# Decay-weighted attention scores inside a chunk: quarters of 32 keys in place of levels 8, 16, 32 and 64

### Which function is being tuned?

```python
def _attn_ref(q, k, v, a_re, a_im):
    mag = np.sqrt(a_re * a_re + a_im * a_im)
    scale = np.minimum(mag, 0.999) / (mag + 1e-06)
    a_re_n, a_im_n = (a_re * scale, a_im * scale)
    for t in range(S):
        new_re = ar * S_re - ai * S_im          # ar, ai: the gates of step t
        new_im = ar * S_im + ai * S_re
        S_re, S_im = (new_re + k[t] x v[t], new_im)
        y[t] = q[t] @ S_re

x = attention output as (3072, 384)
h = x @ w_in (384 x 2048);  x = relu(h)**2 @ w_out (2048 x 384)
g = x @ w_gate; val = x @ w_val (384 x 1536)
out = (silu(g) * val) @ w_out2 (1536 x 384)
```

### Which lines change?

The chunk is cut into four quarters of 32 keys. Near scores (inside a quarter) are one product for each quarter and head: 32 keys against 80 columns, which are the quarter's own 32 queries and scaled copies of them for a distance of 1, 2 and 3 blocks of 8 (24, 16 and 8 columns). Far scores (between quarters) take one set of keys scaled to the end of their quarter (KX) and three sets of scaled queries (QX): quarter 0's keys against 96 queries, quarter 1's against 64, quarter 2's against 32. The matmuls write 32 PSUM partitions each. Masked copies are four of 128 partitions into near_sb, and four copies of 32 partitions take near_sb to the diagonal of AT. ScalarE makes six copies of far scores in place of four. There are 56 matmuls for the scores of a chunk before and after (112 records). DT is laid out with the head first, and has 77 columns in place of 80.

```diff
--- before.py
+++ after.py
@@ -35,9 +35,10 @@
 CH = 128
 HALF = CH // 2
 BLK = 8
-LEVELS = (8, 16, 32, 64)
-NG = 2 * len(LEVELS) + 2
-ND = NG * 8
+QT = 32
+NQ = CH // QT
+NB = QT // BLK
+OWN = sum(QT - d * BLK for d in range(NB))
...
+def factor_columns():
+    names = [("near", d, (NB - d) * NQ) for d in range(1, NB)] + [("key", 0, NB * (NQ - 1))]
+    names += [("query", q, NB * (NQ - q)) for q in range(1, NQ)] + [("start", 0, NB * NQ), ("end", 0, 1)]
+    at = np.cumsum([0] + [count for _, _, count in names])
+    return {(kind, i): slice(int(a), int(a) + count) for a, (kind, i, count) in zip(at, names)}, int(at[-1])
+COLUMNS, ND = factor_columns()
 def span_table():
     s = np.arange(CH)
     mids = np.arange(0, CH, BLK) + BLK // 2
...
+    spans = {}
+    for d in range(1, NB):
+        spans["near", d] = [(m - d * BLK, m) for m in mids if m % QT >= d * BLK]
+    spans["key", 0] = [(m, (m // QT + 1) * QT) for m in mids if m < CH - QT]
+    for q in range(1, NQ):
+        spans["query", q] = [(q * QT, m) for m in mids if m > q * QT]
+    spans["start", 0] = [(0, m) for m in mids]
+    spans["end", 0] = [(0, CH)]
+    assert all(len(spans[g]) == c.stop - c.start for g, c in COLUMNS.items())
+    return np.stack([(s >= lo) & (s < hi) for g in COLUMNS for lo, hi in spans[g]], axis=1)
 def constant_tables():
@@ -73,14 +87,10 @@
     f = [x.astype(np.float32) for x in (np.eye(CH), run_sum, around_mid, suffix, span_table())]
     mats = np.concatenate(f, axis=1)
...
+    local, tq = np.arange(CH)[:, None] % QT, np.arange(QT)[None, :]
+    masks = [(local // BLK == tq // BLK) & (local <= tq)]
+    masks += [(local // BLK == tq // BLK - d)[:, d * BLK:] for d in range(1, NB)]
+    masks = np.concatenate(masks + [np.zeros((CH, CH - OWN))], axis=1).astype(np.float32)
     return mats, masks
...
@@ -206,10 +215,11 @@
...
+        QN = A("QN", [KR, H, NQ, OWN])
+        KT0 = A("KT0", [KR, H, CH])
+        QX, KX = A("QX", [KR, H, 6 * QT]), A("KX", [KR, H, 3 * QT])
+        DT = A("DT", [KR, H, ND])
+        near_sb = A("near_sb", [P, H, QT])
...
@@ -273,42 +283,28 @@
                                       for early, late in ((4, 0), (5, 1), (7, 1)))
         D_SUMS = lambda n: banks[6 if n <= PLAIN else 1][0:ND, 0:HD]
...
+        q_chunk = QN[:, :, :, 0:QT]
+        quarter = lambda q: slice(QT * q, QT * (q + 1))
+        SECTION = [slice(sum(QT - i * BLK for i in range(d)), sum(QT - i * BLK for i in range(d + 1)))
+                   for d in range(NB)]
+        QUERIES = {1: slice(0, 3 * QT), 2: slice(3 * QT, 5 * QT), 3: slice(5 * QT, 6 * QT)}
+        FAR, LATE = 3 * QT, slice(384, 512)
+        def factors(kind, i, q):
+            x = DT[:, :, COLUMNS[kind, i]].rearrange("p h (q b a) -> p h q b a", q=q, a=1)
+            return bc(x, [KR, H, q, x.shape[3], BLK])
+        def blocks(x):
+            return x.rearrange("p h q (b e) -> p h q b e", e=BLK)
+        def far_scores(r, rows, cols):
+            x = banks[0][rows, 0:4 * FAR].rearrange("p (g c) -> p g c", g=4)
+            return x[:, :, cols]
         four = lambda b, rows: banks[b][0:rows, :].rearrange("p (h t) -> p h t", h=4)
...
@@ -672,54 +668,51 @@
                 act.wait_ge(ev["pY"], n - 1)
                 for i in range(2):
                     act.wait_ge(ev["pQT"], 2 * n - 1 + i)
-                    src = four(i, KR).rearrange("p h (r t) -> p h r t", r=2)
+                    src = four(i, KR).rearrange("p h (q t) -> p h q t", q=NQ)
                     act.activation(q_chunk[:, 4 * i:4 * i + 4, :, :], src, ACT.Copy).then_inc(ev["QTev"], 1)
...
+            def far_halves(n):
+                act.wait_ge(ev["pX"], n)
                 for r in range(2):
...
+                    act.activation(AT[0:HALF, r::2, HALF:CH],
+                                   far_scores(r, slice(HALF * r, HALF * (r + 1)), slice(QT, FAR)), ACT.Copy)\
+                        .then_inc(ev["far"], 1)
+            def far_quarters(n):
+                act.wait_ge(ev["pX"], n)
                 for r in range(2):
-                    src = banks[0][HALF * r:HALF * (r + 1), PAIRS[64]].rearrange("p (h t) -> p h t", h=H // 2)
-                    act.activation(AT[0:HALF, r::2, HALF:CH], src, ACT.Copy).then_inc(ev["c64"], 1)
+                    act.activation(AT[quarter(0), r::2, quarter(1)], far_scores(r, quarter(2 * r), slice(0, QT)),
+                                   ACT.Copy).then_inc(ev["far"], 1)
+                    src = banks[0][quarter(3 - 2 * r), LATE].rearrange("p (g c) -> p g c", g=4)
+                    act.activation(AT[quarter(2), r::2, quarter(3)], src, ACT.Copy).then_inc(ev["far"], 1)
+            def own_quarters(n):
+                act.wait_ge(ev["pY"], n - 1)
+                act.wait_ge(ev["sel"], NB * n)
+                for q in range(NQ):
+                    act.activation(AT[quarter(q), :, quarter(q)], near_sb[quarter(q), :, :], ACT.Copy)\
+                        .then_inc(ev["own"], 1)
             def evac_y(n):
                 act.wait_ge(ev["pY"], n)
@@ -801,14 +794,14 @@
                     high_theta(n + 1)
                 if n + 2 <= NC:
                     squares(n + 2)
-                copy64(n)
+                far_halves(n)
                 works(n, 5, 6)
                 if nxt:
                     sines(n + 1)
                 works(n, 7)
                 if n + 2 <= NC:
                     real_size(n + 2)
-                copy32(n)
+                far_quarters(n)
                 works(n, 8)
                 if n + 1 < len(PIECES1):
                     weight1(n + 1)
@@ -839,14 +832,14 @@
                 squares(n + 2)
                 if n == EARLY:
                     split_x(0)
-                copy64(n)
+                far_halves(n)
                 if KT3 <= n + 1:
                     weight1(n + 1)
                 works(n, 4)
                 sines(n + 1)
                 works(n, 5)
-                copy32(n)
-                copy16(n)
+                far_quarters(n)
+                own_quarters(n)
                 real_size(n + 2)
                 log_tables()
                 log_size(n + 2)
...
-            def to_middle8_Q(n):
+            def near_queries(n, distances):
                 dve.wait_ge(ev["DTev"], 2 * n)
                 dve.wait_ge(ev["QTev"], 2 * n)
...
+                for d in distances:
+                    dve.tensor_tensor(blocks(QN[:, :, :, SECTION[d]]), blocks(QN[:, :, :, d * BLK:QT]),
+                                      factors("near", d, NQ), ALU.mult).then_inc(ev["scN"], 1)
+            def far_keys(n):
                 dve.wait_ge(ev["KTev"], 2 * n)
...
+                dve.wait_ge(ev["pX"], n - 1)
+                src = KT0[:, :, 0:CH - QT].rearrange("p h (b e) -> p h b e", e=BLK)
+                f = DT[:, :, COLUMNS["key", 0]].rearrange("p h (b a) -> p h b a", a=1)
+                dst = KX[:, :, :].rearrange("p h (b e) -> p h b e", e=BLK)
+                dve.tensor_tensor(dst, src, bc(f, [KR, H, NB * (NQ - 1), BLK]), ALU.mult).then_inc(ev["scX"], 1)
+            def far_queries(n):
+                dve.wait_ge(ev["pX"], n - 1)
+                for q in range(1, NQ):
+                    dst = QX[:, :, QUERIES[q]].rearrange("p h (q t) -> p h q t", t=QT)
+                    dve.tensor_tensor(blocks(dst), blocks(QN[:, :, q:NQ, 0:QT]), factors("query", q, NQ - q),
+                                      ALU.mult).then_inc(ev["scX"], 1)
+            def select_near(n):
+                dve.wait_ge(ev["pN"], n)
+                dve.wait_ge(ev["own"], NQ * (n - 1))
+                for d in range(NB):
+                    mask = masks_sb[:, SECTION[d]].rearrange("p (a t) -> p a t", a=1)
+                    if d:
+                        dve.wait_ge(ev["sel"], NB * (n - 1) + d)
+                    dve.copy_predicated(near_sb[:, :, d * BLK:QT], bc(mask, [P, H, QT - d * BLK]),
+                                        near_scores[:, :, SECTION[d]]).then_inc(ev["sel"], 1)
+            def own_quarters(n):
                 dve.wait_ge(ev["pY"], n - 1)
...
+                dve.wait_ge(ev["sel"], NB * n)
+                for q in range(NQ):
+                    dve.tensor_copy(AT[quarter(q), :, quarter(q)], near_sb[quarter(q), :, :]).then_inc(ev["own"], 1)
             def to_start(n):
                 if first(n):
                     return
...
+                dve.wait_ge(ev["scX"], 4 * n)
+                dve.wait_ge(ev["pN"], n)
+                x = blocks(q_chunk)
+                dve.tensor_tensor(x, x, factors("start", 0, NQ), ALU.mult).then_inc(ev["scF"], 1)
             def state(n):
@@ -1162,25 +1140,23 @@
             def chunk(n):
                 nxt = n < NC
-                to_middle8_Q(n)
+                near_queries(n, (1,))
                 if nxt:
                     low_gates(n + 1)
-                to_border16_K(n)
-                to_border16_Q(n)
+                near_queries(n, (2, 3))
+                far_keys(n)
                 if nxt:
```

(171 more changed lines are left out.)

3 lines of the change are left out of this document (removed).

### What did one profiled run look like?

How to read it: one execution, slowest core, us unless ns; L and a number is a source line. 1 busy time by engine, 2 the same in 40 slices (tenths; PEclk the granted TensorE clock), 3 DMA queues, 4 the chain that set the end, 5 groups by cost and what they waited for, 6 DMA issues and landing times.

```text
span 1181.1 us, 24475 instructions
## 1 busy us (share of the span) xinstructions
PE 1120.2 (95%) x9864; PEld 1027.2 (87%) x9864; DVE 672.8 (57%) x993; ACT 654.1 (55%) x1286; POOL 276.3 (23%) x301
## 2 busy tenths in 40 slices
PE   3659899999999999999999999999999999999998
PEld 2448789999999999999999999898888888888887
DVE  5978998888878988888887112442212222222222
ACT  6777888787887887887875445421212222112211
POOL 2003335344434433443344444000000000000000
PEclk8878999999999999999999999999999999999999
DMA  3422222112211211221120122400000000000000
GB/s 130 138 81 69 82 62 63 53 56 64 73 62 42 62 62 54 63 65 53 62 62 22 41 95 95 134 27 27 28 1 27 27 27 27 1 28 1 27 1 27
DMA packets 42895, 62.53 MB, mean 53 GB/s; under 512 B 3872, under 2 KB 36256, under 8 KB 42400
## 3 DMA queue, kind: packets, MB, share of 16 engines
q1 hardware_dynamic: 42784, 60.97, 16.6%
HBM read 46.77 MB, written 14.16 MB: 52 GB/s over the span
## 4 chain that ended last, share of the span: by engine, by line
PE 82%; DVE 7%; ACT 5%; issue 4%; DMA 2%; SPq 1%; POOL 0%; DVEq 0%; POOLq 0%; ACTq 0%
PE bank L1589 8%; PE bank L1590 8%; PE bank L1588 8%; PE bank L1488 5%; PE bank L1508 5%; PE bank L1490 5%; PE bank L1489 5%; PE bank L1512 5%; PE bank L1510 5%; PE bank L1612 4%; PE bank L1608 4%; PE bank L1610 4%; PE bank L1392 2%; PE bank L1410 2%; PE bank L1380 1%
## 5 line engine op out<-in xcount | busy, mean ns | idle before, releaser
L1287 DVE TENSOR_TENSOR prod<-bank,silu 128x512 f32<-128x512 f32 x72 | 49.8, 691 | 291.5 <-PE bank L1590 282.3
L558 POOL CAST ghi<-rg 128x384 fp32r<-128x384 f32 (+1 forms) x144 | 96.7, 671 | 408.7 <-ACT rg L753 408.4
L905 ACT ACTIVATE silu<-bank 128x512 f32<-128x512 f32 x60 | 35.9, 598 | 269.6 <-PE bank L1590 269.6
L560 POOL TENSOR_TENSOR glo<-rg,ghi 128x384 fp32r<-128x384 f32 (+1 forms) x144 | 170.9, 1187 | 11.5
L1488 PE MATMUL bank<-xhi,win_hi 128*128 128x384 f32 (+1 forms) x432 | 141.9, 328 | 10.3 <-DVE xlo L1159 6.4
L1508 PE MATMUL bank<-ghi,wout_hi 128*128 128x384 f32 (+1 forms) x432 | 139.2, 322 | 1.1 <-POOL glo L560 0.8
L1490 PE MATMUL bank<-xhi,win_lo 128*128 128x384 f32 (+1 forms) x432 | 138.3, 320 | 0.0
L1489 PE MATMUL bank<-xlo,win_hi 128*128 128x384 f32 (+1 forms) x432 | 138.3, 320 | 0.0
L1510 PE MATMUL bank<-glo,wout_hi 128*128 128x384 f32 (+1 forms) x432 | 137.5, 318 | 0.0
L1512 PE MATMUL bank<-ghi,wout_lo 128*128 128x384 f32 (+1 forms) x432 | 137.5, 318 | 0.0
L750 ACT ACTIVATE rg<-bank 128x384 f32<-128x384 f32 (+1 forms) x144 | 64.9, 451 | 81.4 <-PE bank L1490 80.4
(11 more groups left out here) (158 smaller groups left out, 2647.2 us busy)
## 6 DMA issues: line engine op xcount, KB each, us to landing
gates_sb<-in_gates SPq DMA_DIRECT2D x48, 192.0 KB, 2.5
qk_sb<-in_qk SPq DMA_DIRECT2D x24, 384.0 KB, 3.0
v_sb<-in_v SPq DMA_DIRECT2D x24, 192.0 KB, 2.5
xT_scratch<-yT SPq DMA_DIRECT2D x48, 96.0 KB, 2.0
x<-y1T_scratch SPq DMA_DIRECT2D x6, 768.0 KB, 4.4
out<-o_sb SPq DMA_DIRECT2D x5, 768.0 KB, 3.5
xin<-xT_scratch SPq DMA_DIRECT2D x6, 576.0 KB, 4.0
y1T_scratch<-y1s SPq DMA_DIRECT2D x6, 576.0 KB, 3.8
```

The lines of the kernel that those rows point to most:

```text
L558: pool.tensor_copy(ghi[:, g, 0:t], rg[:, j % 2, 0:t]).then_inc(mlp1["hi"], 1)
L560: pool.tensor_tensor(glo[:, g, 0:t], rg[:, j % 2, 0:t], ghi[:, g, 0:t].bitcast(F32), ALU.subtract)\
```

### What were the times without the change?

| what | value |
|---|---|
| time, median of 3 | 1183.54 us |
| profiled execution, its own time / its span | 1182.72 us / 1181.1 us |
| TensorE (PE) busy over the span | 1120.2 us, 95% |
| VectorE / ScalarE / GpSimd busy | 672.8 / 654.1 / 276.3 us |
| 0 to 100 us: PE / DVE / ACT busy, granted clock | 55.66 / 75.60 / 69.22 us, 0.81 |
| 100 to 165 us | 57.31 / 57.87 / 55.92 us, 1.00 |
| 165 to 365 us | 198.10 / 169.97 / 163.62 us, 1.00 |
| 365 to 640 us | 273.47 / 230.61 / 220.18 us, 1.00 |
| 640 to 1181 us | 535.68 / 138.72 / 145.22 us, 1.00 |
| PE waits between 150 and 640 us, longest group | 2.3 us in 4 times (transposes of keys, for ScalarE's yT) |
| PE waits up to 165 us, longest group | 14.6 us in 3 times (outputs, for ScalarE's copy of level 16, L715) |
| masked copies to AT between 150 and 640 us (DVE) | 64x512 730 ns, 64x256 434 and 445 ns |

### What happened to the run time?

Run time went down by 0.84%.

The kernel after takes 1173.03 us (median of four runs, 1172.19 to 1175.07) against 1183.43 us before: ratio 0.9916, 95% interval 0.99 to 0.9931. That is 10.4 us faster, where 25 us were forecast, and just above the range (1149 to 1172). The profiled execution took 1175.07 us, with a span of 1173.1 us.

The account below looks back on a forecast made before the run. TensorE was taken to bound the kernel from chunk 4 on. From 1183.5 us, 29 us came off for shorter scores and 4 us were added back for waits at theta: 1158.5 us, range 1149 to 1172.

Parts of the forecast that it names:

- Weights of 32 columns on four strips: TensorE's scores: 112 records at 18 to 22 ns take 2.0 to 2.5 us, about 29 us gained over 21 chunks.
- The forecast's other side: TensorE's scores: 80- and 96-column matmuls on four strips do not overlap, 40 ns each, 1204 us; chance of slower 0.07.
- The gain eats the margin of theta: TensorE's phase sums: theta is ready 1.6 us early, scores' gain uses that up, some chunks wait; 4 us taken off.
- Chunks 1 to 3: nothing much changes: First chunks, bound by VectorE and ScalarE: ScalarE's four own copies replace four slightly smaller ones, with little effect.
- VectorE stays even: VectorE: six masked copies (3.2 us) give way to four smaller and four plain ones (2.3 us), plus slightly more scaling.
- ScalarE pays 0.3 us: ScalarE: the change costs it about 0.3 us more, while it only has to keep up with TensorE.

### Why the prediction came out too low

The main cause of the outcome: the scores of a chunk became 1.67 us shorter on TensorE, which bounds the kernel from chunk 4 on, and nearly half of that was lost at once because TensorE now arrives at the phase sums before theta, the phase that they sum, is ready: theta comes out of a chain over TensorE (the block sums), ScalarE and VectorE that did not get shorter. Over 19 chunks the scores gave up 31.6 us and the stretch up to and with the phase sums took back 14.5 us. Issuing the block sums, with which the chain to theta begins, 1.6 us earlier brought the kernel from 1173.0 to 1164.6 us; the same edit on the kernel before changed nothing (1184.1 against 1184.1 us).

- **Weights of 32 columns on four strips take 18 to 22 ns a record, 2.0 to 2.5 us a chunk.** Right, and slightly careful: 17.7 and 16.9 ns, 1.94 us in place of 3.61. Over 21 chunks that is about 35 us (an estimate, 31.6 us in 19 chunks carried to 21) where 29 had been forecast. Two rows with 32-wide weights in the trace before had shown the rate. The forecast's other side, 40 ns a record and 1204 us, did not come.
- **The gain eats the margin of theta, and that costs 4 us.** The mechanism was right, the size wrong; this is the term that failed most. The margin was read in one chunk, where VectorE's subtraction for the low part of theta took 0.56 us and left 1.6 us. That is so in every third chunk only, where GpSimd does nothing beside it. In two of three chunks GpSimd's own subtraction runs at the same moment, the operation takes 1.27 us, and the margin was 1.0 us. A gain of 1.67 us overruns that by 0.7 us, and with the 0.15 us that always pass between theta and TensorE's start it is the 0.8 us by which the work up to the phase sums grew there (1.67 to 2.50 us); in every third chunk it grew by 0.2 us. The 4 us did not follow from the forecast's own numbers either: a gain of 1.1 to 1.6 us would have stayed inside a margin of 1.6 us. Measured were 14.5 us in 19 chunks.
- **Chunks 1 to 3: nothing much changes.** Wrong. In these chunks the outputs on TensorE waited for the last copies of ScalarE already before the change (14.6 us in three chunks), so additions there count. ScalarE's copies in front of the outputs grew from 1.90 us to about 2.8 us in each chunk (the last four, now those of the diagonal, from 1.14 to 1.73 us, those ahead of them from 0.76 to 1.06 us), and the outputs of the third chunk came 3.4 us later. Of these, 2.4 us stood already at a load of gates that ScalarE waits for in that chunk; it is issued behind VectorE's scaling, which had grown from 1.8 to 2.7 us ahead of it. With the four diagonal copies of these chunks on VectorE the load came 3.2 us earlier and the kernel took 1168.7 us, 4.4 us less. What the longer scaling on VectorE costs there was not tried. The lower granted clock in the first 100 us of the profile after (0.72, before 0.81) is not the reason: a kernel with the same first three chunks and 0.81 was as late there.
- **VectorE stays even, ScalarE pays 0.3 us.** From chunk 4 on, nearly: six masked copies of 3.2 us became four of together 1.34 us and four plain copies of 388 ns each, 2.9 us together where 2.3 us had been estimated. ScalarE's copies of far scores grew by 0.3 us a chunk (1.49 to 1.80 us). VectorE's busy time between 165 and 640 us rose from 400.6 to 413.4 us, most of that because 2% more chunks fit in there, and it still waited for the arctangent ahead of theta (2.37 us in one chunk).
- **What the forecast left out.** TensorE also waits longer at the transposes, for ScalarE's output copy: 3.7 us in 19 chunks. No run took that wait away alone, so its cause is argued from the trace only.

The losses at theta and in the first three chunks are most of the gap: with the block sums earlier and the diagonal copies moved, the kernel took 1159.0 us. That this is so near the 1158.5 us forecast for the change alone is chance: the scores gave 6 us more than forecast, the earlier block sums brought back 8.4 us net of the 14.5 us at theta, and the moved copies put the outputs of chunk 3 ahead even of the kernel before (95.0 against 96.6 us). With the phase sums issued later instead, the wait for theta vanished and the time stayed (1171.8 us), since ScalarE's sines and copies then came later and TensorE waited for those.

### What carries over to other kernels?

When one engine bounds a kernel that runs a loop, take the margin of every chain that it meets behind the shortened part, and take it over many turns of the loop, not from one row: the median and the extremes of each operation in the chain. In each turn a shorter stretch is worth its gain up to the margin of that turn. Here the rest came back in part when the chain was started earlier, and hardly when its result was used later. Judge stages with another bound (here the first three chunks) apart: there four copies of 0.4 us in each of three turns, on another engine's path, cost 4.4 us.

### What did the hardware show beyond expectation?

- The same subtraction on VectorE (128 x 384) takes 0.56 or 1.27 us, the longer time in two of three chunks, always when GpSimd's subtraction runs beside it. The time of one row can hide that.
- A copy of 32 x 256 by ScalarE takes 374 ns out of PSUM and 414 ns out of SBUF (medians), and on VectorE the copy out of SBUF took 273 to 291 ns when GpSimd did nothing and up to 1.07 us when it did (388 ns in the mean between 150 and 640 us).
- Products with 32-wide weights on four strips: 17.7 ns a record with 80 columns and 16.9 ns with 32 to 96 columns, so here their number set the time more than their columns did.
